# Attention: the maximum is subtracted from the projected queries on ScalarE instead of VectorE

**Profiler page.** One profiled execution on the slowest core, in us unless ns is written; L12 is line 12 of the kernel. 1 busy time (PEld: TensorE's weight loads), 2 busy tenths in 40 slices (PEclk: granted clock), 3 DMA queues, 4 the chain that ended last, 5 costly groups with the idle time before them and its releaser, 6 DMA issues. The chain is left out here.

```text
span 1855.2 us, 30417 instructions
## 1 busy us (share of the span) xinstructions
PE 1769.2 (95%) x9360; PEld 1423.2 (77%) x9361; DVE 1138.8 (61%) x1792; ACT 757.9 (41%) x1689; POOL 393.4 (21%) x516
## 2 busy tenths in 40 slices
PE   8999999996999999999999999999589999999997
PEld 7888888885777777777777777778378888888885
DVE  6888888885776777777777777766622222222222
ACT  6677777763444444444444444433111111111111
POOL 2222222222222222222222222200211121122121
PEclk9999999998999999999999999999889999999999
DMA  4444434432444443434353535300564115111510
GB/s 152 157 130 142 153 124 150 145 105 81 165 152 156 157 159 142 158 141 161 124 191 119 181 124 185 122 35 1 204 257 184 45 45 216 40 45 40 216 46 28
DMA packets 75924, 239.96 MB, mean 129 GB/s; under 512 B 9390, under 2 KB 9518, under 8 KB 70768
## 3 DMA queue, kind: packets, MB, share of 16 engines
q1 hardware_dynamic: 66928, 209.87, 32.5%
q0 software_dynamic: 8960, 29.63, 4.5%
HBM read 144.04 MB, written 96.21 MB: 129 GB/s over the span
## 5 line engine op out<-in xcount | busy, mean ns | idle before, releaser
L719 PE MATMUL ps_h<-x_hi,w_in_split 128*128 128x512 f32 x1152 | 390.2, 400 | 15.8 <-POOL x_lo L647 11.3
L733 PE MATMUL ps_y<-w_out_split,g_hi 128*128 128x512 f32 x1152 | 357.3, 391 | 11.7 <-DVE g_lo L935 11.7
L719 PEld LDWEIGHTS ps_h<-x_hi,w_in_split 128*128 128x128 f32 x1152 | 217.5, 189 | 93.6 <-issue 27.8
L678 POOL TENSOR_TENSOR e_split<-e_raw,e_split 128x512 fp32r<-128x512 f32 x128 | 165.5, 1293 | 579.0 <-ACT e_split L824 579.0
L733 PEld LDWEIGHTS ps_y<-w_out_split,g_hi 128*128 128x128 f32 x1152 | 214.7, 188 | 63.9 <-DVE g_lo L935 19.8
L818 ACT ACTIVATE angle<-angle,half_pi 128x512 f32<-128x512 f32 x144 | 104.3, 724 | 375.2 <-DVE angle L958 375.2
L719 PE MATMUL ps_h<-x_lo,w_in_split 128*128 128x512 f32 x576 | 225.8, 392 | 0.0
L733 PE MATMUL ps_y<-w_out_split,g_lo 128*128 128x512 f32 x576 | 224.5, 390 | 0.0
L1240 PE MATMUL ps_out<-w_sb,t_hi 128*128 x624 | 199.4, 400 | 1.8 <-DVE t_lo L1407 1.8
L1227 PE MATMUL ps_hid<-w_sb,r_hi 128*128 x624 | 175.8, 404 | 2.6 <-DVE r_lo L1387 1.7
L935 DVE TENSOR_TENSOR g_lo<-g,g_hi 128x512 fp32r<-128x512 f32 x144 | 130.8, 908 | 74.4 <-ACT g_hi L800 70.1
(11 more groups left out here) (167 smaller groups left out, 2928.3 us busy)
## 6 DMA issues: line engine op xcount, KB each, us to landing
expert_weights_split<-e_split SPq DMA_DIRECT2D x128, 512.0 KB, 3.8
w_sb<-expert_weights_split SPq DMA_DIRECT2D x40, 1024.0 KB, 6.2
e_raw<-in_moe_w SPq DMA_DIRECT2D x128, 256.0 KB, 3.0
vv<-in_v_pad SPq DMA_DIRECT2D x32, 640.0 KB, 3.8
place<-in_qk_t SPq DMA_DIRECT2D x16, 576.0 KB, 5.9
qk<-in_qk_t SPq DMA_DIRECT2D x16, 576.0 KB, 6.0
x_transposed<-room POOLq DMA_DIRECT2D x32, 288.0 KB, 5.6
place<-x_transposed SPq DMA_DIRECT2D x9, 1024.0 KB, 7.5
```

Of the source, the lines that this page charges most:

```text
L678: nc.gpsimd.tensor_tensor(e_split[f % 2][:, 1, :], e_raw[f % 2][:, :], e_split[f % 2][:, 0, :].bitcast(F32), ALU.subtract).then_inc(elo_do ...
L719: ins = nc.tensor.matmul(ps_h[bank(f)][:, :], w, x[:, c, :], start=(c == 0 and w is hi and x is x_hi), stop=(c == KD - 1 and w is lo))
L733: ins = nc.tensor.matmul(ps_y[j][:, :], x, wout_s[:, f, s, :], start=(f == 0 and n == 0), stop=(f == FT - 1 and n == 2))
```

**Starting point.**

| what | value |
|---|---|
| time, median of 3 runs (lowest to highest) | 1858.65 us (1857.53 to 1860.46) |
| profiled execution: time / span in the trace | 1856.88 us / 1855.2 us |
| TensorE (PE) busy | 1769.2 us, 95% of the span |
| VectorE (DVE) busy | 1138.8 us, 61% |
| ScalarE (ACT) busy | 757.9 us, 41% |
| granted TensorE clock, mean | 0.987 |
| subtraction `pm` (L463), in 200 to 300 us | 24 instructions, 13.4 us, 558 ns each |
| key exponentials (L409, L410), in 200 to 300 us | 138 instructions, 379 and 383 ns each |

**Computes.**

```python
def phi(x):
    proj = np.einsum('bhsd,df->bhsf', x, w_phi)
    proj = proj - np.max(np.abs(proj), axis=-1, keepdims=True)
    return np.concatenate([np.exp(proj), np.exp(-proj)], axis=-1)
q_p, k_p = (phi(q), phi(k))
kv = np.einsum('bhsf,bhsd->bhfd', k_p, v)
z = np.sum(k_p, axis=2)
num = np.einsum('bhsf,bhfd->bhsd', q_p, kv)
den = np.einsum('bhsf,bhf->bhs', q_p, z)[..., None] + 1e-06
return (num / den).astype(np.float32)
```

**Change tried.** VectorE keeps the two maxima of a chunk (`maxima`). The subtraction, one VectorE operation of 128 x 384 for each chunk, becomes three ScalarE activations of 128 x 128 (Identity with the negated maximum as a bias), which follow `exp_k` of the same chunk in ScalarE's order; chunk 2 of a pair follows in the step after. Nothing changes on the other engines.

```diff
--- before.py
+++ after.py
@@ -411,6 +411,21 @@
                                                            scale=-1.0)
                             ins.then_inc(kexp_done, 1)
 
+                        def subtract_max(of_pair, c):
+                            there, (qn, p), k = of_pair
+                            if not there:
+                                return
+                            r = (p + c) % 2
+                            act.wait_ge(q_max_done, NC * k + c + 1)
+                            if c == 0:
+
+                                wait(act, qT_done, NC * (k - 1))
+                            for t in range(CT):
+                                at = CT * c + t
+                                ins = nc.scalar.activation(pm[p][:, at, :], ps_q[r][:, t * FEAT:(t + 1) * FEAT],
+                                                           ACT.Identity, bias=q_neg[p][:, at:at + 1])
+                            ins.then_inc(pm_done, 1)
+
                         def denominators(c):
 
                             if not (mid, last)[c]:
@@ -426,11 +441,14 @@
 
                         now, pair_before = (load, pair, i), (mid, mp, m)
                         exp_k(pair_before, 2)
+                        subtract_max(pair_before, 2)
                         exp_q(0)
                         exp_k(now, 0)
+                        subtract_max(now, 0)
                         denominators(1)
                         exp_q(1)
                         exp_k(now, 1)
+                        subtract_max(now, 1)
                         exp_q(2)
                         denominators(0)
 
@@ -445,7 +463,7 @@
                         mpar = mp[1]
                         m = num(mp)
 
-                        def subtract_max(c):
+                        def maxima(c):
                             if not load:
                                 return
                             r = (par + c) % 2
@@ -456,13 +474,6 @@
                                                     apply_absolute_value=True).then_inc(k_max_done, 1)
                             nc.vector.tensor_reduce(top, q_in, AX.X, ALU.max, negate=True,
                                                     apply_absolute_value=True).then_inc(q_max_done, 1)
-                            dve.wait_ge(q_max_done, NC * i + c + 1)
-                            if c == 0:
-
-                                wait(dve, qT_done, NC * (i - 1))
-                            nc.vector.tensor_tensor(pm[par][:, tiles_of(c), :], q_in,
-                                                    top.unsqueeze(2).to_broadcast([P, CT, FEAT]),
-                                                    ALU.add).then_inc(pm_done, 1)
 
                         def copy_kv():
                             if not mid:
@@ -490,10 +501,10 @@
                                 nc.vector.tensor_tensor(xo[jpar][on, c * HS:(c + 1) * HS], ps_num[h][on, 0:HS],
                                                         rden[c][on, :], ALU.mult).then_inc(xo_done, 1)
 
-                        subtract_max(0)
-                        subtract_max(1)
+                        maxima(0)
+                        maxima(1)
                         normalise(1, between=copy_kv)
-                        subtract_max(2)
+                        maxima(2)
                         normalise(0)
 
                     pipeline(dve, step)
```

**Estimate beforehand.** TensorE, busy 98.62 of 100 us, was taken as the attention's limit. Chunk 0's 0.5 to 0.7 us and chunk 1's 0.75 made about 1.25 a step; 32 x 1.25 = 40 on 1858.65 gave 1899 us, range 1885 to 1911.

**Effect.** New time over old: 1.0235, so slower.

The changed kernel takes 1901.61 us (median of 4 runs, 1899.37 to 1902.31) against 1858.09 us of the kernel before (median of 4 runs): 43.5 us longer, a ratio of 1.0235 (95% interval 1.0218 to 1.0251). The profiled execution took 1899.37 us, with a span of 1897.8 us.

The account below looks back on a forecast made before the run.

Parts of the forecast that it names:

- The cause: In the attention, added activations in ScalarE's queue delay the last query exponential and TensorE's numerators, about 1.25 us a step.
- The delay returns in every step: The next step's denominators, reciprocal, maxima and exponentials hang on the late numerators: 32 x 1.25 = 40 us.
- The step that nothing on VectorE's side would pay this back: In the attention VectorE is not the limit; relief for it alone buys at most the 1.38% that TensorE idles.
- The price of one activation: On ScalarE, two key exponentials of the same shape start 0.25 us apart, so three activations take 0.75 us.
- The group of chunk 2: Chunk 2's three activations on ScalarE fall into idle time before its next maxima, so they add nothing.
- The sizes of the two others: Chunk 0's activations, before the denominator copies, pass on 0.5 to 0.7 us; chunk 1's, before the last query exponential, 0.75.
- next to no slack: On ScalarE the last query exponential begins at 212.69, right when its transpose ends at 212.65.
- VectorE's reciprocal: VectorE's later reciprocal, pushed by chunk 0's activations alone, stays behind the chain through the last query exponential; no size given.
- The faster way: ScalarE, busy 70.27 of 100 us, takes the activations in idle time; TensorE's 1.4% idle goes: 1853 us, chance of faster 0.05.

**Why the prediction was right.**

It forecast 1899 us with a range of 1885 to 1911; measured were 1901.61.

- **The cause, as forecast and as shown.** The time goes up because two of the three groups of activations stand in ScalarE's in-order queue ahead of the last query exponential, for which TensorE's numerators wait, and ScalarE had only about 0.18 us to spare there. The numerators wait about 1.56 us for it instead of 0.17, a step takes 14.1 us instead of 12.7, and 32 steps of 1.385 us more make 44 us, against 43.5 measured. With the chunk 1 group alone behind that exponential instead of before it, and all nine activations kept, the kernel took 1877.1 us instead of 1901.6; with the chunk 2 group alone on ScalarE it took 1858.2, no more than before.
- **The delay returns in every step.** It held: the denominator copies, the reciprocal, the multiplication, the maxima and the key exponentials follow the numerators one after another, and the key exponentials start 6.73 us behind the numerators both before and after the change, so nothing makes up for a late start. (The prediction speaks of ScalarE's maxima; ScalarE takes none, and what it means are the key exponentials that wait for VectorE's maxima.)
- **The step that nothing on VectorE's side would pay this back.** It held: VectorE's three subtractions of about 0.56 us a step are gone, and its waits for the denominators grew from 9.1 us (16 waits) to 30.7 us (14 waits) in the 100 us looked at. VectorE was 86% busy there before. What it dropped did release another engine's work: before the change TensorE's weight loads for a projection waited 8 times for the subtraction, 0.4 us each, but TensorE was still busy with numerators then, and its matrix products lost no time by it. Afterwards these waits are gone and the same loads still stand up to 0.4 us, for nothing that the profile shows.
- **The price of one activation, from the distance of two starts.** It was taken as 0.25 us, from two key exponentials of the same shape. The groups of three start 0.25 us after the last exponential (229.60 and 229.85) and are followed 0.75 us later by the next (233.92 and 234.67); this held. Taken by the length of the records, 0.38 to 0.42 us each, the activations would have come out half to two thirds as dear again. The Trainium skill, on its page "ScalarE: Activation LUTs", section "What ACT_TABLE_LOAD costs", gives an activation with a pointer bias 280 ns plus 0.833 ns an element, and an overlap of about 93 ns back to back; for 128 elements that is, as an estimate, 387 ns long and 294 ns apart. The trace agrees with the length (378 and 383 ns for the key exponentials), and not with the distance: 0.25 us here, and the measured distance is what counts.
- **The change of function.** In the step followed above no start is late where Identity follows an exponential (0.25 us) or an exponential the Identities (0.75 us behind the first of three). The same page of the Trainium skill, section "Table sets: the hidden batching unit", says that identity is in every set of tables, from which it would follow that no set has to be switched here; the trace agrees, with 0.25 us from one to the other.
- **The group of chunk 2, put at nothing.** Right: alone on ScalarE it made 1858.2 us of 1858.9, no difference, as it fills idle time of 1.6 us before the next key exponentials.
- **The sizes of the two others, off in opposite directions.** For chunk 0, 0.5 to 0.7 us was forecast to pass on, because the denominator copies behind it partly wait for TensorE; in fact they moved by 0.77 us, the whole group. For chunk 1, 0.75 us was forecast, without taking off ScalarE's slack of 0.18 us there, which the argument had seen as "next to no slack"; the stretch grew by 0.57 us. The records of the exponentials behind the group, 0.08 us longer to the numerators, were in no term. The forecast of 1.25 us a step is the low end of its own terms (0.5 + 0.75); measured were 1.385 on the mean of two steps, 43.5 us in all instead of 40. That the time came within 3 us of the forecast is in part luck, since the two sizes were off in opposite directions.
- **VectorE's reciprocal, said to stay behind the chain.** True in the change, where both groups count. With chunk 0 alone on ScalarE, and also with chunk 1's group moved behind the exponential, the record names VectorE's multiplications in three waits and the exponential in four, so there the two paths are level; the margin was one group, no more.
- **The faster way, that the activations would fill ScalarE's idle 30%.** It did not come about: an in-order queue can use idle time only where it lies, here before the key exponentials (1.6 us) and before the denominators (1.5 us), and the change put only one of three groups there.

**What to carry to other kernels.**

Before work is moved to a less busy engine, read that engine's timeline for one step and put each added instruction where the engine waits, not where the data becomes ready: the same nine activations cost 43.5 us in one order and 18.2 us with one call moved by a line. Slack on a chain that returns every step is used up once, so two delays on it cost more together than the sum of each alone (43.5 against 37.4 us, and 1.385 against 1.23 us a step). No order was run in which chunk 0's group too stands in idle time, so whether the whole move can be had for nothing stays open. Price a short instruction by the distance between starts in a full queue, not by its record.

**What was not expected of the hardware.**

Query exponentials that start right behind a group of activations with a bias have longer records, 0.57 and 0.58 us, than those that start when the record before them has ended (0.49 and 0.48 us), though they start as close behind one another (0.37 against 0.38 to 0.39 us); from the last query exponential's start to the numerators it is 0.08 us more (1.08 against 1.00). With the change, TensorE's granted clock stayed at 1.00 of full speed, 2.4 GHz, in the stretch from 200 to 300 us, though the engine idled for about 11% of it and waited some 1.5 us in each step.
